# Normalised rows of eleven units turned by DMA, shorter row-reversed copies, one unit's k on TensorE

## What was changed

The normalised rows of eleven units (stage-1 units 4 to 7 and all of stage 2 but its first) are no longer transposed on TensorE. ScalarE parts each chunk into 16-bit planes (`split_x`), a transposing DMA turns it (`turn_x`), and ScalarE joins the halves into the place of the normalised rows (`join_x`), two chunks in slot 10 and one in slot 11. Statistics and normalising are moved one slot earlier for most of these units. The fourth unit (unit 3) gets its k transposed on TensorE, as units 0 to 2 have it. The row-reversed copies are cut into three per sequence and issued at set points of the SyncE queue.

```diff
-TURN_COPIES = 5
+TURN_COPIES = 8
...
+        self.next_split_slot = 10
         self.rows_slot, self.range_slot = 9, 3
+        self.k_turned = self.x_turned = False
+        self.nth_transpose, self.x_before, self.units_before = n, 0, 0
...
-    def turned_by_dma(self):
-        return self.b > 0
+    def rstd_count(self, i):
+        if self.first():
+            return i + 1
+        if not isinstance(self.b, int) or self.b > 0:
+            return 4 + 2 * (self.n - 3) + (1 if i < 2 else 2)
+        return self.n + 2
...
+ONE[3].next_split_slot = JH - 1
+for u in ONE[4:]:
+    u.k_turned = True
+for u in ONE[4:-1]:
+    u.x_turned, u.x_before, u.units_before = True, ONE[4].base, ONE[4].n
+ONE[-1].nth_transpose = 4
+FIRST_TURNED = ONE[4].base
...
+class UnitOfTwo(Unit):
+    def __init__(self, b, half):
+        super().__init__(N1 + 2 * b + half, B + b, UT * half, UT, half)
+        if isinstance(b, int) and b == half == 0:
+            self.nth_transpose = 5
+        else:
+            self.x_turned, self.x_before, self.units_before = True, ONE[4].base + 2 * UT, ONE[4].n + 2
+
+    def rstd_count(self, i):
+        return self.n + 8
...
+        x_planes = sb("x_planes", [P, UT, 2 * DM], U16)
+        xT_planes = sb("xT_planes", [P, UT, 2 * KD, P], U16)
...
+        JOINS = {10: (0, 1), 11: (2,)}
...
+        def xT_over(u):
+            xn = xn_two if isinstance(u, UnitOfTwo) else xn_one
+            return xn[:, :, :].rearrange("p c t -> p (c t)").rearrange("p (k t) -> p k t", k=KD)
+
+        def xT_rows(u, k):
+            return xT_over(u)[:, k, :] if u.x_turned else bank[k][:, 0:u.cols]
...
+            def turn_x(u):
+                for c in range(UT):
+                    n = u.base + c - u.x_before
+                    sp.wait_ge(x_split, n + 1)
+                    if not (isinstance(n, int) and n < UT):
+                        sp.wait_ge(x_joined, n - UT + 1)
+                    sp.dma_start_transpose(xT_planes[:, c, :, :], x_planes[:, c, :]).then_inc(x_turned[c], 16)
...
+            def turn_rows(n, part):
+
+                done = turned[n // 2]
+                if part == 0:
+                    sp.dma_start(turned_dram[n:n + 1, FT * P, :], x1_dram[n:n + 1, 0, :]).then_inc(done, 16)
+                    to, rows = slice(0, FT * P), slice(HALF, HALF - FT * P, -1)
+                elif part == 1:
+                    to, rows = slice(FT * P + 1, FT * P + 1 + HALF // 2), slice(S - 1, S - 1 - HALF // 2, -1)
+                else:
+                    to, rows = slice(FT * P + 1 + HALF // 2, (FT + UT) * P), slice(S - 1 - HALF // 2, HALF, -1)
+                sp.dma_start(in_thirds(turned_dram[n, to, :]), in_thirds(x1_dram[n, rows, :])).then_inc(done, 16)
...
+            AFTER_K = {5: (0, 0), 6: (0, 2), 7: (1, 1)}
+            AFTER_STORE = {5: (0, 1), 6: (1, 0), 7: (1, 2), 8: (2, 0)}
+            for u in ONE[3:]:
+                attending = ONE[u.n - 1]
+                turn_k(attending, 1)
+                load_qa(u)
+                turn_k(attending, 2)
+                load_k(u)
+                if u.n in AFTER_K:
+                    x1_stored(AFTER_K[u.n][0] + 1)
+                    turn_rows(*AFTER_K[u.n])
+                load_v(u)
+                if attending.x_turned:
+                    turn_x(attending)
+                turn_k(u, 0)
                 store_x1(u.b - 1, u.c0 // UT)
-            for half in range(2):
-                sp.wait_ge(stored[half], 16 + 16 * 2)
-            turn_top(0, turned[0])
-            load_unit(ONE[-2])
-            store_x1(B - 2, 0)
-            turn_bottom(0, turned[0])
-            load_unit(ONE[-1])
-            store_x1(B - 2, 1)
+                if u.n in AFTER_STORE:
+                    x1_stored(AFTER_STORE[u.n][0] + 1)
+                    turn_rows(*AFTER_STORE[u.n])
...
+            def split_x(u, c, xn):
+                act.wait_ge(xn_ready, u.base + c + 1)
+                act.activation(x_planes[:, c, :].rearrange("p (two t) -> p two t", two=2),
+                               xn[:, c, :].bitcast(U16).rearrange("p (t two) -> p two t", two=2),
+                               ACT.Copy).then_inc(x_split, 1)
+
+            def join_x(u, c):
+                xT = xT_over(u)
+                act.wait_ge(x_turned[c], 16 * (u.n - u.units_before + 1))
+                if c == 0:
+                    act.wait_ge(x_split, u.base - u.x_before + UT)
+                act.activation(xT[:, :, c * P:(c + 1) * P].bitcast(U16).rearrange("p k (t two) -> p two k t", two=2),
+                               xT_planes[:, c, :, :].rearrange("p (two k) t -> p two k t", two=2),
+                               ACT.Copy).then_inc(x_joined, 1)
...
             def high_xT(u, k, scale=1.0):
-                act.wait_ge(xT_summed, KD * u.n + k + 1)
-                act.activation(m.xnT[u.par][0][:, k, 0:u.cols], bank[k][:, 0:u.cols], ACT.Copy,
-                               scale=scale).then_inc(xT_high, 1)
+                if u.x_turned:
+                    act.wait_ge(x_joined, u.base - u.x_before + UT)
+                else:
+                    act.wait_ge(xT_summed, KD * u.nth_transpose + k + 1)
+                act.activation(m.xnT[u.par][0][:, k, 0:u.cols], xT_rows(u, k), ACT.Copy, scale=scale).then_inc(xT_high, 1)
...
+                if u.x_turned and slot == 9:
+                    for c in range(UT):
+                        split_x(u, c, xn_one)
+                if slot == 10 == u.next_split_slot and following and following.k_turned:
+                    split_k(following, 0)
+                if u.x_turned and slot in JOINS:
+                    for c in JOINS[slot]:
+                        join_x(u, c)
...
+                        if j == 8 + half:
+                            for c in range(UT):
+                                split_x(following, c, xn_two)
+                        for c in JOINS.get(j, ()):
+                            join_x(following, c)
...
+                if u.x_turned and slot == 8:
+                    prepare_k(following, 0)
                 if slot in u.outputs:
                     add_odd(u, u.outputs.index(slot))
+                if u.x_turned and slot == 8:
+                    final_statistics(u)
+                if u.x_turned and slot == 9:
+                    normalise(u, x_rows(u), xn_one)
...
-                if slot == 7:
+                if slot == 7 - half:
                     for i in range(UT):
                         dve.wait_ge(u_ready, UT * n + i + 1)
                         statistics(u, i, rows[:, i, :])
-                if slot == 8:
+                if slot == 8 - half:
...
-                for k in TRANSPOSES_ONE.get(slot, ()):
+                for k in () if u.x_turned else TRANSPOSES_ONE.get(slot, ()):
                     if k == 0:
                         attention_done(u)
                     transpose_x(u, k, xn_one)
...
-                for k in TRANSPOSES.get(j, ()):
-                    if half == 1 and last:
-                        continue
-                    if k == 0:
-                        if half == 1:
-                            banks_read_after_dim(b + 1)
-                        elif last:
-                            pe.wait_ge(m.xnT_ready, KD * (u.n + 1))
-                        else:
-                            pe.wait_ge(seq_ready, KD * (2 * b + 4))
-                    transpose_x(unit_of_two(b + half, 1 - half), k, xn_two)
```

More of the change, by code:

```diff
@@ L332, in pipeline @@
             step_in = spare[:, 4, 0:3 * PAIRS].rearrange("p (i h) -> p i h", i=3)
-            step_out = spare[0:1, 5, 0:2 * PAIRS * D].rearrange("p (two h e) -> p two h e", two=2, h=PAIRS)
+            step_out = spare[0:1, 5:7, :].rearrange("p two (h e) -> p two h e", h=PAIRS)
         u_front = sb("u_front", [P, UT, DM])
@@ L384, in pipeline @@
         k_split = sem("k_split")
+        x_split = sem("x_split")
+        x_turned = [sem(f"x_turned{c}") for c in range(UT)]
+        x_joined = sem("x_joined")
         kT_turned = sem("kT_turned")
@@ L525, in turn_k @@
             def turn_k(u, c):
-                if not u.turned_by_dma():
+                if not u.k_turned:
                     return
@@ L563, in in_thirds, with x1_stored @@
                 return rows.rearrange("r (k c) -> k r c", k=TURN_PARTS)
[L565 to L575, removed]
+            def turn_rows(n, part):
[8 more added lines that the diff above has]
+                sp.dma_start(in_thirds(turned_dram[n, to, :]), in_thirds(x1_dram[n, rows, :])).then_inc(done, 16)
+            def x1_stored(batches):
+                for half in range(2):
+                    sp.wait_ge(stored[half], 16 + 16 * batches)
             def load_rows(n):
@@ L601, in _ @@
             turn_k(ONE[-1], 2)
+            turn_rows(2, 1)
+            turn_rows(2, 2)
             sp.wait_ge(s_ready, ONE_CHUNKS)
@@ L615, in _ @@
             store_x1(B - 1, 1)
[L616 to L620, removed]
+            x1_stored(B)
+            for part in range(3):
```

(57 more changed lines are left out.)

36 lines of the change are left out of this document (9 added, 27 removed).

## The computation

```python
# stage 0, gated linear attention
for t in range(S):
    state = alpha[:, :, t, :, None] * state + einsum('bhd,bhe->bhde', k[:, :, t], v[:, :, t])
    y[:, :, t] = einsum('bhd,bhde->bhe', q[:, :, t], state)
x = y.transpose(0, 2, 1, 3).reshape(B, S, 384)
# stage 1, normalised MLP
xn = (x - mean(x)) / sqrt(var(x) + 1e-6) * g_ln
x = x + maximum(xn @ w_ch1, 0) @ w_ch2        # 384 -> 1536 -> 384
# stage 2, Fourier mixing, normalised MLP with weights of its own
u = x + real(fft(fft(x, axis=1), axis=2))
un = (u - mean(u)) / sqrt(var(u) + 1e-6)
out = u + maximum(un @ w2_ch1, 0) @ w2_ch2
```

## Where the time went without the edit

| what | value |
|---|---|
| time, median of 3 | 790.0 us (789.71 to 790.12) |
| the profiled execution | 790.14 us, span 788.6 us |
| PE (TensorE) busy | 760.9 us, 96% |
| DVE (VectorE) busy | 455.6 us, 58% |
| ACT (ScalarE) busy | 244.1 us, 31% |
| ScalarE's joining of turned k (L818) | 18 of 1222 ns |
| ScalarE's parting of k (L809) | about 1.05 us each |
| PE waiting for joined k (L1489) | 19.1 us in 4 waits, the longest 9.7 us |
| SyncE's issue of one transposing DMA | 1222 ns at the least, 10580 ns at the most |

### One profiled run, no edit

One profiled execution on the slowest core, in us unless ns is written; L12 is line 12 of the kernel. 1 busy time (PEld: TensorE's weight loads), 2 busy tenths in 40 slices (PEclk: granted clock), 3 DMA queues, 4 the chain that ended last, 5 costly groups with the idle time before them and its releaser, 6 DMA issues.

```text
span 788.6 us, 16984 instructions
## 1 busy us (share of the span) xinstructions
PE 760.9 (96%) x6994; PEld 735.8 (93%) x6994; DVE 455.6 (58%) x1056; ACT 244.1 (31%) x448; POOL 56.2 (7%) x112
## 2 busy tenths in 40 slices
PE   8999998999999897799999999999999999999998
PEld 8889887899998796799999999999999999999998
DVE  7878765857576464476496775437443564342422
ACT  3443251443432421424334332112221232211211
POOL 1100000000000000000002300210012000300000
PEclk9999998999999999799999999999999999999999
DMA  9352334242432612613423521030002000000000
GB/s 245 109 160 72 78 94 98 55 119 74 90 82 71 129 43 88 133 42 94 143 70 101 198 67 48 31 101 31 2 31 96 36 0 24 6 0 31 1 31 30
DMA packets 51660, 58.24 MB, mean 74 GB/s; under 512 B 18636, under 2 KB 46532, under 8 KB 51588
## 3 DMA queue, kind: packets, MB, share of 16 engines
q1 hardware_dynamic: 51588, 57.23, 26.0%
HBM read 43.65 MB, written 13.37 MB: 72 GB/s over the span
## 4 chain that ended last, share of the span: by engine, by line
PE 85%; DMA 5%; DVE 3%; issue 3%; ACT 2%; SPq 1%; POOL 0%; POOLq 0%; DVEq 0%; ACTq 0%
PE h L103 13%; PE acc L103 11%; PE h L104 11%; PE h L105 11%; PE acc L105 11%; PE acc L104 11%; DMA kT_planes<-k_planes 3%; PE side_bank L1546 2%; PE side_bank L1568 2%; PE side_bank L104 2%; PE side_bank L105 2%; PE side_bank L103 1%; PE side_bank L1489 1%; PE side_bank L1559 1%; PE side_bank L1477 1%
## 5 line engine op out<-in xcount | busy, mean ns | idle before, releaser
L177 DVE SCALAR_TENSOR_TENSOR hT_low<-h,hT_high 128x384 fp32r<-128x384 f32 (+1 forms) x204 | 108.2, 530 | 193.2 <-ACT hT_high L172 192.8
L103 PE MATMUL h<-xnT_high,w_high 128*128 128x384 f32 (+1 forms) x612 | 209.4, 342 | 0.9 <-DVE w_low L236 0.9
L104 PE MATMUL h<-xnT_low,w_high 128*128 128x384 f32 (+1 forms) x612 | 200.3, 327 | 0.0
L105 PE MATMUL h<-xnT_high,w_low 128*128 128x384 f32 (+1 forms) x612 | 200.2, 327 | 0.0
L172 ACT ACTIVATE hT_high<-h 128x384 fp32r<-128x384 f32 (+1 forms) x204 | 96.1, 471 | 323.7 <-PE h L105 323.5
L103 PE MATMUL acc<-w_high,hT_high 128*128 128x384 f32 x576 | 194.6, 338 | 1.1 <-DVE hT_low L177 1.1
L105 PE MATMUL acc<-w_high,hT_low 128*128 128x384 f32 x576 | 193.4, 336 | 0.0
L104 PE MATMUL acc<-w_low,hT_high 128*128 128x384 f32 x576 | 192.9, 335 | 0.0
L103 PEld LDWEIGHTS h<-xnT_high,w_high 128*128 128x128 f32 x612 | 116.0, 189 | 5.4 <-DVE w_low L236 1.0
L104 PEld LDWEIGHTS h<-xnT_low,w_high 128*128 128x128 f32 x612 | 116.3, 190 | 0.0
L105 PEld LDWEIGHTS h<-xnT_high,w_low 128*128 128x128 f32 x612 | 116.1, 190 | 0.0
(11 more groups left out here) (144 smaller groups left out, 789.8 us busy)
## 6 DMA issues: line engine op xcount, KB each, us to landing
stage<-w_dram SPq DMA_DIRECT2D x24, 384.0 KB, 3.5
x_scratch<-x_unit SPq DMA_DIRECT2D x8, 576.0 KB, 3.1
a_in<-alpha_dram SPq DMA_DIRECT2D x6, 672.0 KB, 5.0
q_in<-q_dram SPq DMA_DIRECT2D x6, 672.0 KB, 7.2
k_in<-k_dram SPq DMA_DIRECT2D x6, 672.0 KB, 5.5
v_in<-v_dram SPq DMA_DIRECT2D x6, 576.0 KB, 3.7
xb<-x_scratch SPq DMA_DIRECT2D x4, 576.0 KB, 4.3
xb<-x_turned SPq DMA_DIRECT2D x4, 576.0 KB, 7.2
```

The costliest lines, as they stand in the source:

```text
L103: pe.matmul(out, wh, xh, start=start, stop=False)
L104: pe.matmul(out, wh, xl, start=False, stop=False)
L105: return pe.matmul(out, wl, xh, start=False, stop=stop)
L177: dve.scalar_tensor_tensor(out=self.hT[1][:, j % H_SLOTS, 0:u.cols], in0=self.hps[j % H_BANKS][:, 0:u.cols], scalar=0.0, in1=self.hT[0][:, ...
```

## A guess before measuring

TensorE, busy 96% of the span, was taken to bound the kernel. 790 - 18 (k waits) - 5.5 + 2 (fourth unit's k) - 13.5 (x transposes) + 8 (stage-1 stalls) = 763, put at 762 us, range 754 to 773.

## Measured

The kernel now needs 2.8% less time.

The changed kernel takes 768.7 us (median, 766.06 to 768.91) where the kernel before takes 790.06 us. The ratio is 0.9721, 95% interval 0.9699 to 0.9743. The profiled execution took 768.51 us, its span is 767.0 us.

What follows compares the result with a forecast made beforehand.

Steps and rivals of the forecast that it cites:

- Waits behind the row-reversed copies: Two units before the last stage-1 transposes: excess of 6.7 and 12.1 us from late k; short copies remove nearly all, 18 us.
- single short copies, each issued some 8 us or more ahead of the next turn: SyncE queue: replacing long row-reversed copies this way should remove nearly all the excess from late k turns, 18 us.
- The fourth unit's k: Fourth unit: 3.8 us idle TensorE and low clock, together some 5.5 us, removed; twelve small transposes give back 2 us.
- Transposes of x in stage 2: Nine transposes with switch of work, about 1.25 us per unit, 13.5 us in eleven units of both stages; joined rows in time.
- Transposes of x in stage 1: Four units: slot 11 relu 3 to 4 us later, last hidden-tile product 1.5 to 2.5 us late; 8 us lost.
- The way to slower: x turns queue behind copies and loads, eleven units each start over 3 us late: about 795 us; chance of slower 0.04.
- The sum: Whole kernel: 790 - 18 - 5.5 + 2 - 13.5 + 8 = 763; some stalls may be shorter, so 762 us.

## Review

### Why the prediction was right, and what was mis-sized in it

The change makes the kernel 2.8% faster, 768.7 us instead of 790.06. The main cause is that TensorE no longer waits for transposed k: 19.1 us of waits became 5.4, and the spells of low clock behind them mostly went too (mean granted clock 0.985 before, 0.996 after). With the row-reversed copies cut short and the fourth unit's k on TensorE, and no normalised rows turned by DMA at all, the kernel took 770.6 us where the kernel before took 789.05 beside it, 18.4 us less. Second comes the transposing of the normalised rows that left TensorE in stage 2, 6.8 us. The forecast was 762 us, in a range of 754 to 773.

**Waits behind the row-reversed copies.** I said that short copies would save nearly all of the 18 us. In the two periods that a late k disturbed (55.0 and 60.4 us before, 48.3 undisturbed) it is right: the trace shows 15.5 us less in them net of what turning x costs there, and 18.2 us less (115.4 to 97.2) where x is turned in stage 2 only. But the step "single short copies, each issued some 8 us or more ahead of the next turn" failed in one place above all: a k turn of the last stage-1 unit is issued 6.6 us behind a short copy, with the first tables of stage 2 between them, and the prediction had no term for it. The tables' issues held SyncE for 5.25 us, so the turn went out 1.5 us late; it landed 6.0 us after its issue, TensorE waited 3.0 us, and the granted clock was 0.75 and 0.56 in the 10 us around and behind this wait. From one unit's first product to the next unit's, that period of TensorE grew from 48.4 to 54.5 us. With only this copy moved behind the turn the kernel took 762.1 us and that period was 48.5 us; with the copy left and only the tables moved, 763.7 and 49.7 us. These 6.1 us are the largest single part of my error of 6.7 us. One more short copy stood only 5.1 us ahead of a k turn; that turn landed after 5.3 us and TensorE waited 0.9 us. With the long copies back in the changed kernel it took 780.2 us, so the new copies bring some 11.5 us net.

**The fourth unit's k.** Forecast 5.5 us less 2 us for its small transposes on TensorE. Measured: 6.9 us in its period, and 6.6 us (789.55 to 782.95) with that part alone in the kernel before. So this term was mis-sized: 3.5 us net against 6.9. The transposes of k do not show as a cost, and no run separates them; two more waits of that period (0.5 and 0.6 us) went with the 3.8 us one.

**Transposes of x in stage 2.** Forecast 1.25 us each, measured 1.0 us: six periods fell from 43.3 to 42.3 us (one to 42.5) and the seventh from 38.5 to 37.4. That is close to the 0.98 us which nine transposes take in the chain; TensorE changes work at a smaller price than I took for it. The joined rows came in time in all seven, as forecast. Undone in stage 2 alone, the seven periods were 6.8 us longer together.

**Transposes of x in stage 1.** Forecast a loss: 8 us of stalls against 5 us saved, so 3 us, because ScalarE parts x late and the relu of the last slot would wait behind the joins. The mechanism was right, though most of the delay came at the parting: ScalarE waited 2.8 us in each of the four units for the normalised rows from VectorE. With the relu moved ahead of the second join its wait went and an equal one came at the next unit's first product; the four periods did not change (199.9 us). The last relu came 3.0 us late (I said 3 to 4) and the last product of hidden tiles waited 1.0 us in each of four units (I said 1.5 to 2.5); in one unit the next unit's first product waited 1.2 us more for its input. Each wait of 1.0 us cost about 1.2 us of TensorE's stream: from the start of the last matmul ahead of the wait to the next start 1.36 us passed instead of 0.17. With these turns undone the four periods of TensorE were 5.3 us shorter and the kernel took 764.0 us; some of the 5.3 us was waiting for k (0.9 and 1.3 us in the third of them), and some 0.3 us in each of the four is explained by no wait in the trace; that stays open. By the times the loss is 2 to 5 us: 772.7 against 770.6 us with no x turned in stage 2, where the intervals overlap, 762.1 against 759.2 us with the copy moved in both, where they do not, and 768.7 against 764.0 us.

**The way to slower.** It was that x turns queue behind copies as the k turn had (13.2 us). None did: the longest landing of a turned x was 4.0 us, and in one unit, for example, the copy ahead was issued at 208.2 us and the first turn at 223.6 us.

**The sum.** By the traces, from 783.7 us (start of the last additions) to 762.1: 1.3 us at the start (granted clock 0.83 before and 1.00 after for 10 us, in work that the change does not touch), 6.9 for the fourth unit's k, 12.8 in the four periods with turned x and short copies, minus 6.1 in the next, and 6.8 in stage 2, together 21.7 us. My sum had 0, 3.5, 15, 0 and 8.75: some 27 us (eleven times 1.25 is 13.75, which I wrote as 13.5). The largest errors, the late turn (6.1 us) and the fourth unit's k (3.4 us), have opposite signs, and 1.3 us came from a clock that the change does not set: that the total lies within 7 us of the forecast is in part luck. The clock at the start was 0.83 or 1.00 in the traces of the other kernels as well.

### What to carry to other kernels

Moving work from the busiest engine to a longer way round (part, DMA, join) pays only where the unit has that time to spare: in stage 2 each such move gave the full 1.0 us, in stage 1 it cost more than it gave, and the version with it in stage 2 alone and one copy moved took 759.2 us, the best of all. If such a way is too long, a new order on the engine in between only moves the wait, as the relu put ahead of a join showed (766.8 us, the same ratio).

A queue that carries short urgent transfers should be looked at issue by issue: one 384 KB copy of short rows ahead of a turn cost 1.3 us, 1 MB of table loads nothing, and both together 6.1 us. The same late transfer cost 2.4 us or 6.1 us in two kernels with the same code there, in part by whether the clock fell after it, so judge such faults by several traces.

### What the runs showed of the hardware

The price of a late turn varied. The same turn of k in eight kernels, one trace each: TensorE's idle time there, the granted clock in the stretch of 5 us with the end of the pause and in the next, and the period of unit 7, the last but one of stage 1, from first product to first product, which is 48.4 us in the kernel before:

| kernel | idle, us | clock | period, us |
|---|---|---|---|
| changed, one copy moved | 0 | 1.00, 1.00 | 48.5 |
| changed, tables behind the turn | 1.2 | 1.00, 1.00 | 49.7 |
| turned x in stage 2 only | 1.8 | 0.85, 0.81 | 51.7 |
| turned x in stage 1 only | 2.3 | 1.00, 1.00 | 50.7 |
| short copies alone | 2.3 | 0.91, 0.75 | 52.2 |
| changed, relu ahead of the second join | 2.6 | 0.81, 0.85 | 52.6 |
| changed | 3.0 | 0.75, 0.56 | 54.5 |
| no x turned | 3.5 | 0.87, 0.50 | 54.6 |

The same pause of 2.3 us was followed by full clock in one trace and by 0.75 in another, so the length of the pause does not alone tell the clock. The waits of 1.0 to 1.3 us in the changed kernel stand in stretches with a clock of 1.00. A higher mean clock does not always go with a shorter time: the changed kernel took 766.06 us at 0.998 and 768.5 to 768.9 at 0.996, but with turned x in stage 2 only it took 760.9 us at 0.996 and 763.4 at 0.998.

A DMA that turns 128 rows of 768 16-bit values holds the SyncE queue for 1.2 us and lands 2.8 us after its issue; three in a row take 3.9 us to issue. Behind row-reversed copies SyncE was held much longer: 10.6 us for a turn behind two long ones, 1.8 us for a turn issued 5.1 us behind a short one, 5.25 us for two table loads right behind a short one, which took 1.5 us with no copy ahead. So a copy of short rows costs the queue's issuer, too, not only the engines. The Trainium skill says in "DMA: Bandwidth & Descriptors", section "Queues, rings and completion order", that all DMAs of one issuing engine (SyncE here) share one row of rings, and that each DMA engine consumes a ring in order. The traces agree: the turn landed 6.0 us after its issue behind copy and tables, 5.7 us behind the copy alone, and at most 4.4 us after it behind the tables alone.

The Trainium skill gives about 275 ns for one 128x128 bf16 transpose on TensorE in one kernel's context ("TensorE: Matmul & The Clock Gate", section "Part 4: PE-mode transpose"). The float32 ones here have the same duration (273 ns), but nine in a row took 0.98 us, 0.11 us each, and that is what leaving them out is worth.
